# Four joints of a fused attention, routing and gated-MLP kernel: order of the first loads, of a copy in attention, and engines for two late copies

### Which function is being tuned?

```python
# attention: 8 heads of 64; heads 0-3 attend to the last 32 positions, heads 4-7 to
# earlier positions of the same class modulo 32
scores = scale * q @ k.T ; scores = where(mask, scores, -1e9)
attn = softmax(scores) @ v
# mixture of 8 experts, one expert per token
e_idx = argmax(x @ w_gate); gate_w = softmax(x @ w_gate)[e_idx]
eom = sigmoid(x @ w_output_gate)
out[mask_e] = gate_w * eom[:, e] * (relu(x[mask_e] @ w1[e]) @ w2[e])
# gated MLP behind an RMS norm, d_ff = 1536
xn = x / sqrt(mean(x*x) + 1e-6) * rms_g
y = (silu(xn @ w_gate) * (xn @ w_val)) @ w_out
```

### What was edited?

It touches four places.

- The first loads: v of a unit is loaded behind q and k of the next unit.
- In attention, where the unit to be copied is unit 1 of a batch, ScalarE issues its q^T and k^T copy before the exponentials of the step.
- In the last slot, VectorE makes the high part of the first half of h^T itself, before it subtracts; ScalarE copies the second half only.
- In the last step of the last pass, the products with the high part of u are issued for all three tiles first and wait for the high part only; those with the low part follow. ScalarE copies output tile 1, VectorE tiles 0 and 2.

```diff
 # sync: the first loads
                 load_qk(ONE(0), w, w, wait=False)
-                load_v(ONE(0), w, w, wait=False)
+                if w:
+                    load_v(ONE(0), w - 1, w - 1, wait=False)
+            load_v(ONE(0), QKB - 1, QKB - 1, wait=False)
...
 # sync: the last stores
-                sp.wait_ge(o_copied, ST + t + 1)
+                if t == 1:
+                    sp.wait_ge(last_copied, 1)
+                else:
+                    sp.wait_ge(o_copied, ST + t // 2 + 1)
...
 # scalar: attention
             def attn_step(n, j, more=True, tile=True):
+                early = (j + LEAD) % UNITS == 1
+                if tile and early:
+                    copy_qkT((j + LEAD) % UNITS, n + LEAD)
                 if more:
                     exps((j + 1) % UNITS, n + 1, first=isinstance(n, int) and n == 0)
-                if tile:
+                if tile and not early:
                     copy_qkT((j + LEAD) % UNITS, n + LEAD, first=isinstance(n, int) and n + LEAD < QSB)
...
 # scalar: copy_hT
-                for half in range(2):
+                last = isinstance(s, int) and s == SLOTS - 1
+                for half in range(1 if last else 0, 2):
...
 # scalar: the end
+            act.wait_ge(out_ready, NM * MTT - 1)
+            act.wait_ge(o_stored[1], 16 * (NM - 1))
+            act.activation(o_buf[1][:, :], ps[:, 5, :], ACT.Copy).then_inc(last_copied, 1)
...
 # vector: copy_out
-                for t in range(MTT):
+                for t in range(0, MTT, 2 if isinstance(mm, int) and mm == NM - 1 else 1):
...
 # vector: last_h_low_part
-                dve.wait_ge(h_copied, 2 * (SLOTS - 1) + half + 1)
+                if half:
+                    dve.wait_ge(h_copied, 2 * (SLOTS - 1) + 1)
+                else:
+
+                    dve.wait_ge(slots_done, SLOTS)
+                    dve.wait_ge(h_low, 2 * (SLOTS - 1))
+                    dve.wait_ge(h_tr_ready, 2 * (SLOTS - 1) + 1)
+                    dve.tensor_copy(h_t[:, 0, rows, :], ps[:, 4, :].rearrange("p (c t) -> p c t", c=4))\
+                       .then_inc(h_last_high, 1)
+                    dve.wait_ge(h_last_high, 1)
...
 # tensor: output
                 pe.wait_ge(u_high, kk + 1)
+                at = PLACE["out", g] * BLOCK + c4 * 512
+                if isinstance(mm, int) and mm == NM - 1 and j == FC - 1:
+                    for i, (pa, pb) in enumerate(PASSES):
+                        if i == 2:
+                            pe.wait_ge(u_low, kk + 1)
+                        for t in range(MTT):
+                            last = mm_(ps[:, 4 + t, :], u_split[:, j % 2, pa, t * P:(t + 1) * P],
+                                       arena[:, at + pb * CH:at + pb * CH + 512], start=False, stop=i == 2)
+                            if i == 2:
+                                last.then_inc(out_ready, 1)
+                    return
                 pe.wait_ge(u_low, kk + 1)
```

More of the change, by code:

```diff
@@ L333, in build @@
         scale_sq_ready = sem("scale_sq_ready")
+        h_last_high = sem("h_last_high")
         h_last_low = sem("h_last_low")
+        last_copied = sem("last_copied")
         last_stored = sem("last_stored")
@@ L845, in copy_hT @@
                     high = act.activation(h_t[:, 0, rows, :], src, ACT.Copy)
-                    if isinstance(s, int) and s == SLOTS - 1:
+                    if last:
                         high.then_inc(h_copied, 1)
@@ L1635, in output @@
                     pe.wait_ge(o_copied, mm * MTT)
-                at = PLACE["out", g] * BLOCK + c4 * 512
                 for t in range(MTT):
```

### What did one profiled run look like?

How to read it: one execution, slowest core, us unless ns; L and a number is a source line. 1 busy time by engine, 2 the same in 40 slices (tenths; PEclk the granted TensorE clock), 3 DMA queues, 4 the chain that set the end, 5 groups by cost and what they waited for, 6 DMA issues and landing times.

```text
span 938.4 us, 16792 instructions
## 1 busy us (share of the span) xinstructions
PE 915.7 (98%) x5593; PEld 802.8 (86%) x5594; DVE 454.1 (48%) x756; ACT 326.2 (35%) x765; POOL 284.6 (30%) x310
## 2 busy tenths in 40 slices
PE   9999995999999999999999999999999999999998
PEld 6888872888888888888889999999999999999997
DVE  5888868855517366464074332323333333333223
ACT  5666671444444443444332212212122112121111
POOL 2333353368667577774210000100010011001000
PEclk9999996999999999999999999999999999999999
DMA  7777773666436266455040000100010001000000
GB/s 167 184 182 178 212 271 104 211 192 212 134 134 224 90 211 196 141 157 166 14 146 1 23 23 1 41 16 11 23 34 11 22 22 45 0 0 21 13 1 34
DMA packets 94070, 90.77 MB, mean 97 GB/s; under 512 B 65712, under 2 KB 66160, under 8 KB 94032
## 3 DMA queue, kind: packets, MB, share of 16 engines
q1 hardware_dynamic: 82480, 63.75, 22.8%
q0 software_dynamic: 7808, 19.96, 6.5%
q10 hardware_dynamic: 3744, 6.58, 1.9%
HBM read 74.24 MB, written 16.02 MB: 96 GB/s over the span
## 4 chain that ended last, share of the span: by engine, by line
PE 95%; DVE 2%; ACT 1%; POOL 1%; issue 1%; ACTq 0%; DVEq 0%
PE ps L1621 32%; PE ps L1639 16%; PE ps L1539 15%; PE ps L1520 14%; PE ps L1381 4%; PE ps L1359 3%; PE ps L1369 2%; PE ps L1551 2%; PE ps L1335 2%; PE ps L1493 1%; PE ps L1349 1%; PE ps L1437 1%; PE ps L1425 1%; PE ps L1323 1%; PE ps L1598 1%
## 5 line engine op out<-in xcount | busy, mean ns | idle before, releaser
L1621 PE MATMUL ps<-n_t,arena 128*128 (+1 forms) x1728 | 312.8, 335 | 0.0
L1621 PEld LDWEIGHTS ps<-n_t,arena 128*128 128x128 f32 x1728 | 303.4, 188 | 6.1
L1639 PE MATMUL ps<-arena,u_split 128*128 128x512 f32 x648 | 162.8, 395 | 0.9 <-DVE u_split L1258 0.9
L1539 PE MATMUL ps<-arena,h_t 128*128 x600 | 145.5, 396 | 1.6 <-DVE h_t L1289 1.1
L1520 PE MATMUL ps<-arena,x_t 128*128 x600 | 144.4, 397 | 1.0 <-ACT x_t L825 1.0
L1639 PEld LDWEIGHTS ps<-arena,u_split 128*128 128x128 f32 x648 | 119.6, 188 | 23.5 <-ACT u_split L928 1.3
L1539 PEld LDWEIGHTS ps<-arena,h_t 128*128 128x128 f32 x600 | 110.4, 188 | 27.2 <-issue 5.1
L1520 PEld LDWEIGHTS ps<-arena,x_t 128*128 128x128 f32 x600 | 112.1, 190 | 23.9 <-issue 1.6
L1251 DVE TENSOR_TENSOR act_u<-act_u,ps 128x384 f32<-128x384 f32 x72 | 39.7, 552 | 178.2 <-ACT act_u L917 178.2
L1048 DVE CAST arena<-stage 128x2048 fp32r<-128x2048 f32 x39 | 67.2, 1724 | 112.1 <-PE ps L1539 109.4
L612 POOL TENSOR_TENSOR h_t<-h_raw_t,h_t 128x512 fp32r<-128x512 f32 x48 | 89.2, 1860 | 85.8 <-ACT h_raw_t L849 85.3
(11 more groups left out here) (191 smaller groups left out, 926.7 us busy)
## 6 DMA issues: line engine op xcount, KB each, us to landing
stage<-in_moe_w_dram SPq DMA_DIRECT2D x30, 1024.0 KB, 5.2
y_slots<-y_out ACTq DMA_DIRECT2D x25, 256.5 KB, 2.9
x_g<-x_rows SPq DMA_DIRECT2D x18, 256.0 KB, 6.3
v_local<-in_v_dram SPq DMA_DIRECT2D x24, 128.0 KB, 2.9
stage<-in_moe_w_gate_dram SPq DMA_DIRECT2D x3, 1024.0 KB, 5.0
stage<-in_moe_w_val_dram SPq DMA_DIRECT2D x3, 1024.0 KB, 5.0
stage<-in_moe_w_out_dram SPq DMA_DIRECT2D x3, 1024.0 KB, 5.0
qk_in<-in_q_dram SPq DMA_DIRECT2D x24, 96.0 KB
```

The costliest lines, as they stand in the source:

```text
L1539: last = mm_(ps[:, 6, :], h_t[:, pa, cc, :], arena[:, bass.ds(off + col, 512)], start=cc == 0 and n == 0, stop=cc == KF - 1 and n == 2)
L1621: last = mm_(ps[:, 2 * n + j % 2, 0:MT], arena[:, col:col + P], rows, start=cc == 0 and i == 0, stop=cc == KD - 1 and i == 2)
L1639: last = mm_(ps[:, 4 + t, :], u_split[:, j % 2, pa, t * P:(t + 1) * P], arena[:, at + pb * CH:at + pb * CH + 512], start=j == 0 and i == 0 ...
```

### How fast was the old version?

| what | before |
|---|---|
| median of 3 runs | 940.4 us (939.29 to 940.76) |
| profiled execution: its own time | 940.01 us |
| its span | 938.4 us |
| granted TensorE clock, mean | 0.991 |
| TensorE busy | 915.7 us (98%) |
| VectorE, ScalarE, GpSimd busy | 454.1, 326.2, 284.6 us |
| chain that ended last: TensorE's share | 95% |
| the three last stores: first issue begins, last issue ends | 934.54, 936.26 us |

### Faster or slower?

Change in run time: +0.54%.

| what | changed kernel |
|---|---|
| median | 945.1 us (941.6 to 947.3, 8 runs); before, beside it: 939.8 us (938.04 to 942.56, 8 runs) |
| ratio to before | 1.0054, 95% interval 1.0037 to 1.0070: slower by 3.5 to 6.6 us |
| profiled execution | 944.56 us, span 942.9 us (before 938.4) |
| granted TensorE clock, mean | 0.987 (before 0.991) |

The forecast was 941.3 us and no change clear of 0.2%. The kernel is slower by more, and its eight runs spread a little wider (5.7 us from the fastest to the slowest, 4.5 us before).

The account below looks back on a forecast made before the run. TensorE was taken to set the end nearly throughout, so each joint counted as the TensorE wait it opens or closes. From 940.4 us, +2.5, -1.1 and -0.45 gave 941.3 us, range 939.4 to 943.0.

Parts of the forecast that it names:

- The exponentials are held back: Attention, unit 1 of next batch: copying first delays the exponentials, so TensorE's 0.58 us wait grows about 0.8 us, three times: +2.5 us.
- The sum: Whole kernel: 940.4 + 2.5 - 1.1 - 0.45 = 941.3 us, each joint priced by the TensorE wait it opens or closes.
- Last slot: First down products: the 1.1 us wait for the low part of h^T goes entirely, -1.1 us.
- Last step: Output products: high products start once the high part is ready, -0.65 us at TensorE, about -0.45 us at the end.
- First loads: Kernel start: the first eight transposes start where the twelve warming products end and wait for no load, 0 us.
- The strongest other side: Attention: TensorE's slack further on takes up the three delays, only the two late gains stay, 938.9 us; no separate chance given.

### Why was the prediction wrong?

The main cause: the changed order in attention makes ScalarE wait 1.28 us for transposes and holds the exponentials behind the copy, so TensorE idles 1.50 us instead of 0.58 us three times (+2.8 us), and behind two of these three longer idle times, in the profiled run, its clock falls to the lower level, at 1.5 us each (+3.0 us). The last slot gives 1.0 us back; a third fall at 127 us (+1.5 us) and an earlier rise of the clock in the first slot (-1.7 us) nearly cancel. With that order put back alone, the kernel took 939.7 us against 940.7 us for the kernel before; with the changed order alone, 946.5 us; with all four joints and TensorE kept busy in the wait by products that nothing reads, 942.1 us (all against the same 940.7 us). The change as it is took 945.1 us, against 939.8 us.

- *The exponentials are held back; the wait grows by about 0.8 us, three times, +2.5 us.* Right in mechanism and nearly in size: the end of the four held-back exponentials sets the scores' start. They end when forecast, but the scores start 0.14 us behind them and not 0.05 us, so the growth is 0.92 us a time, +2.8 us in all.
- *The sum: three longer waits and nothing behind them.* This is the step that failed. The sum priced a wait as its own length, and a change of the clock at nothing, without a reason. The profile of before had a warning in it: through the routing, where TensorE idles for 6.08 us, the granted clock fell to 0.50, while around the three waits of 0.58 us it stayed at 1.00. TensorE's timeline and two stretches of the kernel before:

```profile
126.24 1.22 PE L1425 MATMUL ps<-ident,x_g 128*128 128x128 f32 x8 [1.16 <-DVE xg_t L1021]
152.85 0.43 PE L1482 MATMUL ps<-id_parts,in_row 128*128 128x50 bf16 x6 [6.08 <-POOL id_parts L651]
...
60.00:70.00 10.00, 9.42 (x126) 8.00 (x122) 7.82 (x23) 6.53 (x25) 3.58 (x10) 1.00 0.75 179
150.00:160.00 10.00, 5.40 (x29) 2.35 (x30) 9.20 (x19) 0.67 (x1) 5.50 (x4) 0.50 0.14 34
```

A wait that nearly triples moves from the second kind towards the first. It was a warning and no more: a wait of 1.16 us in the same profile had the clock at 1.00 right behind it (126 to 130 us), so a fall could be feared from it, but neither its place nor its number read off. In the profiled run of the changed kernel two of the three waits were followed by a fall, and the stage from one batch's first scores to the next took 30.77 us with a fall and 29.31 us without one. The one run that stayed at a mean clock of 0.991, that of before, took 941.6 us, close to the forecast of 941.3 us; the one at 0.983 took 947.3 us. That closeness is partly luck, since the waits cost 0.3 us more than forecast and the last step gained nothing. The range, up to 943.0 us, left no room for it.
- *Last slot: the wait of 1.1 us goes, -1.1 us.* Right: the down products start 0.10 us after the transposes of n, where they had stood still for 1.09 us; 1.0 us gained.
- *Last step: TensorE -0.65 us, the end -0.45 us.* The first half is right, the second is a term that failed too. TensorE's products started 0.68 us earlier, but the end gained nothing; it came 0.1 to 0.2 us later, counted from the ready high part of u, in each of the three profiled kernels that have this new last step. Going through all three tiles pass by pass makes the first tile ready only after seven of nine products, where it had been ready after three, so the first of three stores is issued 0.26 us later. The stores then lie closer together: the last copy ends 0.5 us earlier, but its store, behind the second one in the same queue, is issued only 0.2 us earlier, and it takes 2.4 instead of 2.0 us to land. This is read from the traces; the last step wasn't run by itself, and so small a loss is below what times can show.
- *First loads: 0.* Right as far as can be seen: the transposes start where the warming products end, in every profile. That end wandered from 5.53 to 6.12 us over five profiles, the latest in a kernel whose first loads were the old ones and the earliest in one with the new, but 5.71 and 5.80 with the new ones against 5.84 with the old is no pattern to lean on. It was read in single executions only.
- *The strongest other side: slack in attention takes the delays up.* It didn't: each delay is still there at the next batch, and with the wait filled the three add to 2.64 us, undiminished at the third.

### What carries over to other kernels?

Before moving an operation ahead on an engine that runs its instructions in order, look at what it waits for at its present place: if it already idles for its input, moving it forward moves nothing but what stands behind it. Price a new or longer idle time of TensorE twice, once as the wait and once as a possible fall of its clock behind it, and look for the falls that the profile already has. An earlier last product is worth something only as far as the stores behind it have room.

### What did the runs show of the hardware?

An idle time of 1.5 us in a stretch that is otherwise dense was followed by a fall of the clock, but not every time: of the three in one execution, each 1.50 us long between the same kinds of work, the first had no fall and the other two had. With six products into a free bank, 1.46 us of work, inside it, the clock was at 1.00 at all three in the profiled execution. Two waits for x_out of 0.57 us each, their ends 1.7 us apart, had a fall at the second of them in the three profiles with the changed order in attention and in none of the two with the old order; why isn't shown. The time of one kernel goes with its mean granted clock from run to run: with the changed order alone, 942.8 us at 0.991 and 950.3 us at 0.982. That the number of falls makes this spread is likely, but only one run of each kernel left a trace. The Trainium skill, page "TensorE: Matmul & The Clock Gate", section "What's actually happening", says of the warm-up that it is variable from run to run, since the gate keeps a rhythm of its own that doesn't start with the kernel. The trace agrees: the twelve warming products took 4.27 to 4.86 us in five profiles of the same instructions.

The three last stores move 0.79 MB together. The rate of all DMA in the changed kernel from 930 to 943 us, in 40 equal slices:

```profile
GB/s 0 0 0 0 0 0 0 0 0 0 0 0 0 0 0 0 0 0 0 0 0 0 0 0 0 0 0 0 0 0 0 365 403 403 403 403 416 25 0 0
```

and in the kernel before, in the same window:

```profile
GB/s 0 0 0 0 0 0 0 0 0 0 0 0 0 0 0 0 139 403 328 403 385 403 353 6 0 0 0 0 0 0 0 0 0 0 0 0 0 0 0 0
```

They run at about 403 GB/s with no gap between them, where the rate dipped to 328 and 385 GB/s between the stores before. The Trainium skill, page "DMA: Bandwidth & Descriptors", section "Specifications", gives 435 GB/s as the ceiling of the fabric, so by that figure little room was left. No run here reaches that figure or shows that it is what holds the last store back.
